# Splits and sums of weights in another order in a sparse-attention, experts and Fourier-mixing kernel

### What does this kernel compute?

```python
def _moe2_ref(x, w_ch1, w_ch2):
    X = np.fft.fft(x, axis=1)
    X = np.fft.fft(X, axis=2)
    mixed = np.real(X).astype(np.float32)
    u = x + mixed
    mu = np.mean(u, axis=-1, keepdims=True)
    var = np.mean((u - mu) ** 2, axis=-1, keepdims=True)
    un = (u - mu) / np.sqrt(var + 1e-06)
    ch = np.maximum(un @ w_ch1, 0.0) @ w_ch2      # w_ch1 (512, 2048), w_ch2 (2048, 512)
    return (u + ch).astype(np.float32)
```

### What was edited?

- In each of the steps 1 to 15, `upper1` and `lower1` of the weights four products ahead stand at the head of each product's turn on ScalarE and VectorE, and not behind it; `upper2` and `lower2` of the step's even set of second weights go from the sixth product to the fourth.
- The sums of first weights of steps 3 to 15 are made by VectorE (`weight_sum`, one operation in each of the first four products of a step), not by GpSimd. Those of steps 1 and 2 stay on GpSimd.
- In the transform, batch 0 is worked to its end while batch 1 is begun: the row sums, the middle column and the tables' outputs are made for each batch, and TensorE's program goes back and forth between the batches. The six tiles of batch 0 have one `norm`, and are normalised by VectorE (three) and GpSimd (three), each in a place of its own; the upper and lower parts of the turned rows are taken straight from the banks, 384 columns at a time.
- TensorE waits for the last features of batch 1 (`e_used`) only before the output tile that uses that bank. The first two loads of second weights are issued once batch 1's transform along the sequence is done.
- The last two outputs have buffers of their own, and don't wait for the store that was four before.

```diff
+        def centred_at(n):
+            return cen[:, n % TH, :] if n >= GT else cen_first[n]
+
+        def out_at(n):
+            return out_sb[:, n % OUT, :] if n < NT - 2 else cen[:, n - NT + 2, :]
...
-            sp.wait_ge(b_ps, KC * B + 1)
-            sp.wait_ge(e_ps, B)
+            sp.wait_ge(z_ps, B)
+            sp.wait_ge(ys_ps, FD * B)
             for q in range(M2_RING):
+                if q == 2:
+                    sp.wait_ge(b_ps, KC * B + 1)
+                    sp.wait_ge(e_ps, B)
                 load_second(q)
...
                 b, c = TILES[n] // ST, TILES[n] % ST
-                sp.dma_start(out[b, P * c:P * c + P, :], out_sb[:, n % OUT, :]).then_inc(natural_out[n % TH], 16)
...
             def weight_sums(q):
 
                 pool.wait_ge(m1_in[q % 2], 16 * (q // 2 + 1))
-                if q > 2:
-                    pool.wait_ge(m1l_ok, sets_before(q - 1))
...
-                if g == 0:
-                    pool.wait_ge(e_ps, B)
                 pool.tensor_tensor(raw[6], raw[1], raw[5], ALU.subtract).then_inc(last_sums, 1)
...
                 pool.indirect_dma_start(out=out_rows, out_offset=bass.IndirectOffsetOnAxis(ap=rows_i[:, TILES[n]:TILES[n] + 1], axis=0),
-                                        in_=out_sb[:, n % OUT, :], in_offset=None).then_inc(mirrored_out[n % OUT], 16)
+                                        in_=out_at(n), in_offset=None).then_inc(mirrored_out[n % OUT], 16)
 
             weight_sums(1)
             for c in range(KC):
                 add_mirrored(0, c)
+            pool.wait_ge(cen_ok, TH)
+            for n in range(TH, GT):
+                pool.tensor_scalar(centred_at(n), xa[:, TILES[n], 0:DM], mv_b[:, 2 * n:2 * n + 1], rstd[:, n:n + 1], ALU.subtract, ALU.mult).then_inc(cen_ok, 1)
             last_differences(0)
             weight_sums(2)
             for c in range(KC):
                 add_mirrored(1, c)
-            for q in range(3, QP):
-                weight_sums(q)
             first_differences(1)
             last_differences(1)
-            for q in range(QP, QP + 3):
-                weight_sums(q)
             for n in range(TH, GT):
                 store_mirrored(n)
-            for q in range(QP + 3, PAIRED):
-                weight_sums(q)
             for n in range(GT, GT + TH):
                 store_mirrored(n)
...
+                act.activation(centred_at(n), xa[:, TILES[n], 0:DM], ACT.Identity, scale=rstd[:, n:n + 1], bias=shift_by[:, n:n + 1]).then_inc(cen_ok, 1)
+
+            def upper_first_rows(half, chunks):
+                for c in chunks:
+                    act.wait_ge(ct_ps, 4 * half + c + 1)
+                    act.activation(cT_hi[:, SET_OF[half][c // 2], c % 2, :], turned_bank(0, half, c)[:, 0:HN], ACT.Copy).then_inc(th_ok, 1)
...
             act.activation(rstd[:, 0:1], const("lane"), ACT.Sqrt)
-            even_outputs(0)
-            sine_outputs(0)
-            act.wait_ge(row_ps, 1)
-            act.activation(turned_rows, ROW_BANK[:, 0:B * FD + 1], ACT.Copy).then_inc(row_sb, 1)
-            odd_outputs(0)
-            even_outputs(1)
-            middle_outputs()
-            sine_outputs(1)
-            odd_outputs(1)
             for n in range(RING):
                 upper1(n)
-            along_features(0, range(1))
+            row_outputs(0)
+            even_outputs(0)
+            odd_outputs(0)
+            middle_outputs(0)
+            sine_outputs(0)
+            along_features(0, range(2))
             last_row(0)
-            along_features(0, range(1, KC))
+            along_features(0, range(2, KC))
+            row_outputs(1)
+            even_outputs(1)
+            odd_outputs(1)
+            middle_outputs(1)
+            sine_outputs(1)
...
+                    if k == 0 and q in TURN_AT:
+                        half, c = TURN_AT[q]
+                        turned(1, half, c)
+                        turned(1, half, c + 1)
+                    if p < sets_before(PAIRED):
+                        upper1(p)
                     if k == 0:
                         upper2(2 * q - 1)
-                        if q in TURN_AT:
-                            half, c = TURN_AT[q]
-                            turned(1, half, c)
-                            turned(1, half, c + 1)
                         act.wait_ge(prod_ps, p + 1)
                         act.activation(own_part, hidden_bank(q, 0)[:, 0:HN], ACT.Copy).then_inc(own_sb, 1)
                     elif k == 2:
...
                     elif k == 5:
                         act.wait_ge(summed_ok, sums_before(q) + 4)
                         rectified(q, DOWN, down_sum)
-                        upper2(2 * q)
                     elif k == 6:
                         act.wait_ge(summed_ok, sums_before(q) + 5)
                         rectified(q, ACROSS, across_sum)
-                    if p < sets_before(PAIRED):
-                        upper1(p)
+                    if k == 3:
+                        upper2(2 * q)
...
+            def normalise_first():
+
+                dve.wait_ge(shift_ok, 1)
+                for n in range(TH):
+                    dve.tensor_scalar(centred_at(n), xa[:, TILES[n], 0:DM], mv_b[:, 2 * n:2 * n + 1], rstd[:, n:n + 1], ALU.subtract, ALU.mult).then_inc(cen_ok, 1)
+
+            def lower_first_rows(half, chunks):
+                for c in chunks:
+                    dve.wait_ge(th_ok, 4 * half + c + 1)
+                    at = SET_OF[half][c // 2]
+                    less(cT_lo[:, at, c % 2, :], turned_bank(0, half, c)[:, 0:HN], cT_hi[:, at, c % 2, :]).then_inc(tl_ok, 1)
...
+            def weight_sum(q, j):
+
+                if j == 0:
+                    dve.wait_ge(m1_in[q % 2], 16 * (q // 2 + 1))
+                elif j > 1:
+                    dve.wait_ge(msum_ok, 4 * (q - 1) + (1 if j == 2 else 3))
+                w, sums = m1_raw[:, q % 2], m1_sum[:, q % 2]
+                in0, in1, to, how = ((w[:, 0:2, P:2 * P], w[:, 2:4, P:2 * P], sums[:, 0], ALU.add),
+                                     (w[:, 0:2, 0:P], w[:, 0:2, P:2 * P], sums[:, 2], ALU.subtract),
+                                     (sums[:, 0], w[:, 0:2, 0:P], sums[:, 1], ALU.subtract),
+                                     (w[:, 2:4, 0:P], sums[:, 1], sums[:, 3], ALU.subtract))[j]
+                dve.tensor_tensor(to, in0, in1, how).then_inc(msum_ok, 1)
+
             def lower2(F):
                 dve.wait_ge(m2h_ok, F + 1)
...
             def finish(n):
 
                 dve.wait_ge(*out_ready(n))
-                if n >= OUT:
+                if OUT <= n < NT - 2:
                     dve.wait_ge(*stored(n - OUT))
-                dve.tensor_tensor(out_sb[:, n % OUT, :], OUT_BANK[n % GT][:, :], xa[:, TILES[n], 0:DM], ALU.add).then_inc(o_sb, 1)
-
-            last_places()
-            fold_even(0, 0)
...
-            fold_odd(0, 0)
-            for c in range(1, KC):
-                fold_even(0, c)
-                fold_odd(0, c)
-            fold_even(1, 0)
-            fold_odd(1, 0)
-            fold_rows()
-            for c in range(1, KC):
-                fold_even(1, c)
-                fold_odd(1, c)
-            for n in range(RING):
+            for region in (row_middle, middle):
+                link(dve.memset(region, 0.0))
+            fold(0, 0)
+            last_places()
+            fold(0, 1)
+            fold_rows(0)
+            fold(0, 2)
+            for n in range(2):
                 lower1(n)
-            for c in range(KC):
-                evacuate(0, c)
-                add_back(0, c)
-                statistics(c, c)
+            fold(1, 0)
+            fold(1, 1)
+            evacuate(0, 0)
+            add_back(0, 0)
+            evacuate(0, 1)
+            add_back(0, 1)
+            fold_rows(1)
+            fold(1, 2)
+            evacuate(0, 2)
+            add_back(0, 2)
+            for n in range(GT):
+                statistics(n, n)
             norm(0)
+            for n in range(2, 3):
+                lower1(n)
+            invert(0)
+            normalise_first()
             evacuate(1, 0)
-            invert(0)
+            lower1(3)
+            lower_first_rows(0, range(DC))
+            lower1(4)
+            lower_g(0, OWN, hidden_bank(0, 0)[:, 0:HN])
+            lower_g(0, DOWN, hidden_bank(0, 2)[:, 0:HN])
             evacuate(1, 1)
-            for c in range(KC):
-                statistics(TH + c, TH + c)
-            norm(1)
-            invert(1)
-            lower_set(1, 0, raw[0])
-            lower_set(2, 2, raw[1])
-            lower_g(0, OWN, hidden_bank(0, 0)[:, 0:HN])
-            lower_set(3, 5, raw[3])
-            lower_g(0, DOWN, hidden_bank(0, 2)[:, 0:HN])
-            lower_set(4, 6, raw[2])
+            evacuate(1, 2)
+            lower_first_rows(1, range(DC))
...
             for q in range(1, PAIRED + 1):
                 for k in range(PRODUCTS):
                     p = products_before(q) + k
...
                             lower2(2 * q - 1)
```

(159 more changed lines are left out.)

198 lines of the change are left out of this document (74 added, 124 removed).

### What did one profiled run look like?

The page is one execution under the profiler, slowest core; times in us unless marked ns, Lnnn a source line. Parts: engine busy times, 40 slices in busy tenths (PEclk is TensorE's granted clock), DMA queues, the critical chain, the costliest instruction groups (busy, mean ns, idle before and its releaser), DMA issues.

```text
span 657.6 us, 11052 instructions
## 1 busy us (share of the span) xinstructions
PE 588.8 (90%) x3138; PEld 506.3 (77%) x3139; DVE 408.5 (62%) x1073; ACT 272.7 (41%) x651; POOL 173.0 (26%) x213
## 2 busy tenths in 40 slices
PE   4899999999989999997947787998899899999995
PEld 3799998978768888884637676887787788888884
DVE  4888689788735655338664976444567665555553
ACT  3588776643313534211444533243345233333330
POOL 5666545207301001003020732110531141111001
PEclk9999999999989999999978899988899999999998
DMA  6958633894464338103000511111111241111002
GB/s 162 168 127 180 132 79 106 322 341 161 168 251 153 135 123 289 44 32 128 0 1 0 164 55 40 64 65 53 44 41 56 81 146 64 65 64 65 1 0 97
DMA packets 69454, 70.13 MB, mean 107 GB/s; under 512 B 43104, under 2 KB 51424, under 8 KB 68896
## 3 DMA queue, kind: packets, MB, share of 16 engines
q1 hardware_dynamic: 64528, 55.60, 28.2%
q0 software_dynamic: 3440, 11.32, 4.6%
q10 hardware_dynamic: 1440, 2.64, 1.3%
HBM read 56.66 MB, written 12.89 MB: 106 GB/s over the span
## 4 chain that ended last, share of the span: by engine, by line
PE 63%; DVE 18%; ACT 7%; issue 6%; DMA 3%; SPq 1%; POOL 1%; ACTq 0%; DVEq 0%; POOLq 0%
PE bank L2461 15%; PE bank L2410 13%; PE bank L2272 10%; PE bank L2245 8%; DVE parts L1705 5%; DVE parts L1948 3%; PE bank L2108 3%; ACT parts L1085 2%; ACT arena L883 2%; PE bank L2117 2%; PE bank L2149 2%; ACT parts L1093 1%; PE bank L2257 1%; DMA x_all<-sorted_x 1%; PE bank L2131 1%
## 5 line engine op out<-in xcount | busy, mean ns | idle before, releaser
L2461 PE MATMUL bank<-parts 128*128 128x512 f32 x576 | 155.3, 400 | 13.0 <-DVE parts L1705 10.5
L2410 PE MATMUL bank<-parts 128*128 128x384 f32 x678 | 144.3, 350 | 11.5 <-DVE parts L1705 5.9
L2410 PEld LDWEIGHTS bank<-parts 128*128 128x128 f32 x678 | 126.3, 196 | 25.0 <-issue 12.0
L1705 DVE TENSOR_TENSOR parts<-arena,parts 128x256 fp32r<-128x256 f32 (+3 forms) x168 | 102.9, 628 | 67.1 <-ACT parts L1085 60.1
L2461 PEld LDWEIGHTS bank<-parts 128*128 128x128 f32 x576 | 106.8, 190 | 33.4 <-DVE parts L1948 12.2
L2272 PE MATMUL bank<-parts 128*128 128x512 f32 x312 | 78.8, 404 | 1.3 <-DVE parts L1705 1.0
L1099 ACT ACTIVATE parts<-mid 128x384 fp32r<-128x384 f32 x45 | 23.6, 525 | 128.4 <-DVE mid L2034 60.7
L2245 PE MATMUL bank<-parts 128*128 128x512 f32 x312 | 75.1, 395 | 0.8 <-DVE parts L1705 0.6
L2272 PEld LDWEIGHTS bank<-parts 128*128 128x128 f32 x312 | 57.9, 191 | 13.7 <-DVE parts L1705 1.4
L2245 PEld LDWEIGHTS bank<-parts 128*128 128x128 f32 x312 | 57.4, 188 | 13.0 <-issue 1.2
L789 POOL TENSOR_TENSOR arena<-arena 128x256 f32<-128x256 f32 x15 | 12.5, 837 | 163.7 <-DMA arena<-in_moe_w_ch 163.7
(11 more groups left out here) (264 smaller groups left out, 884.0 us busy)
## 6 DMA issues: line engine op xcount, KB each, us to landing
arena<-in_moe_w_ch SPq DMA_DIRECT2D x32, 512.0 KB, 3.3
mid<-in_moe_w SPq DMA_DIRECT2D x16, 512.0 KB, 5.6
arena<-in_moe_w SPq DMA_DIRECT2D x16, 512.0 KB, 7.2
arena<-in_k SPq DMA_DIRECT2D x16, 192.0 KB, 3.1
arena<-in_q SPq DMA_DIRECT2D x16, 192.0 KB, 4.1
mid<-in_v SPq DMA_DIRECT2D x16, 192.0 KB
x_all<-folded_y SPq DMA_DIRECT2D x6, 512.0 KB, 4.9
x_all<-sorted_x ACTq DMA_DIRECT2D x10, 258.0 KB, 2.8
```

Source lines behind the costliest of these rows:

```text
L1705: return dve.tensor_tensor(out, whole, upper.bitcast(F32), ALU.subtract)
L2410: last = pe.matmul(o[:, 0:HN], wc[:, w % RING, c, :], xc[:, x, c, :], start=(begins and c == 0 and wc is m1_hi and xc is cT_hi), stop=(end ...
L2461: last = pe.matmul(OUT_BANK[tile][:, :], x[:, region, P * t:P * t + P], w[:, F % M2_RING, :], start=(begins and x is g_hi and w is m2_hi), ...
```

### What were the times without the change?

| what | before |
|---|---|
| time, median of 3 (lowest to highest) | 657.0 us (655.74 to 662.37) |
| the profiled execution: its time, its span | 659.36 us, 657.6 us |
| mean granted TensorE clock | 0.971 |
| TensorE matmuls busy | 588.8 us (90%) |
| VectorE busy | 408.5 us (62%) |
| ScalarE busy | 272.7 us (41%) |
| GpSimd busy | 173.0 us (26%) |

### Faster or slower?

Change in run time: -5.0%.

| | before | after |
|---|---|---|
| time, median (executions) | 658.4 us (4) | 625.56 us (4: 621.98 to 629.28) |
| ratio | | 0.9497, 95% interval 0.9421 to 0.9573: 5.0% faster |
| profiled execution: time, span | 659.36, 657.6 us | 625.6, 623.8 us |
| mean granted TensorE clock | 0.971 | 0.985 |

The median before is 657.0 us without a fourth execution, which ran beside the changed kernel. The first lines of the page after; the busy times stand beside those of the table before.

A forecast was written before the change was run, and what follows sets the result against it. TensorE was taken as the bound, with short waits for VectorE. Terms 7 + 4.5 + 2 - 1 + 7 - 1 + 2.2 = 20.7 us off 657.0 gave 636.3; predicted 637 us, range 625 to 650.

The forecast's parts named there:

- The waits in the steps: Steps: TensorE's 10.5 us of waits for lower parts fall by 7, the 9.0 us before transposes by 4.5.
- The clock: Steps: six matmuls after a wait take 2.26 us at a lowered clock; shorter waits give back about 2 us.
- The transform: Transform: 7 us off TensorE's waits of 5.69, 3.50 and 4.2 us; switching and split row sums may cost 1 us.
- switching: Transform: added switching and the split row sums may cost 1 us.
- The sums of weights: Steps: four weight sums a step add work on VectorE, without GpSimd's beside it; 1 us of new waits.
- The end: Kernel's end: the last two outputs' waits for stores, 1.07 and 1.10 us, go: 2.2 us.
- The way to the other side: VectorE's fixed order: TensorE waits 0.5 us more in 15 steps, 5 us in transform; about 664 us; slower by over 1%: 0.07.

### Why was the prediction right in direction and too small in size?

The prediction was 637 us, from 625 to 650. The measured 625.56 us lies inside that range by half a microsecond. The main cause of the outcome is the order of the splits in the steps. With that order alone put into the kernel before, it took 631.46 us, 28.7 of the 33 us gained, and the stretch from the first paired product to the last matmul went from 282.7 to 254.4 us. The new transform and end add about 8 us on top (631.46 to 623.3 us, with the sums of weights on GpSimd in both), and the sums of weights on VectorE take 2 to 4 us back.

**The waits in the steps: right mechanism, one of two sizes too small.** The prediction took 7 off the 10.5 us that TensorE waited for lower parts and 4.5 off the 9.0 us before the transposes, 11.5 us. With the order alone the first group fell by 7.5 us, to 3.0, and the second by 8.0, to 1.0. In all TensorE's idle time in the steps fell from 23.3 to 5.4 us, 18 us. The reason it gave was right: splits stood between sums, or behind them, in programs of fixed order. Between the sixth and the seventh sum stood not only the splits' own 0.4 to 0.7 us, but also 1.42 us in which VectorE waited at its `lower1` until ScalarE had worked through its own row of splits. How the prediction came to 4.5 is not on record. VectorE's idle time is no measure of the gain, though. Before `lower1` it fell from 55.2 us in 46 waits to 3.6 us in 8 with the order alone, but before the lower parts of the hidden layer it rose from 21.7 to 48.5 us. And with only the even second weights' split moved, VectorE still stood 45.3 us before `lower1`, while TensorE's idle time fell to 12.4 us all the same. What counts is which waits stand ahead of a result that TensorE needs next.

**The clock: the step of the prediction that missed.** It gave 2 us for matmuls that run at a lowered clock after a wait. With the order alone TensorE was busy 10.3 us less in the steps for the same matmuls. By the granted clock at most some 8.6 us of that are clock (0.05 of 41.5 us and 0.08 of 81.7 us, an estimate); what makes up the rest wasn't separated. And about 1 us of it, the first paired product's 2.26 us against 1.28 us, comes behind the old transform's wait of 4.20 us, which the order doesn't act on. From 400 to 480 us the granted clock was 0.91 before, and 1.00 with the new order; the levels behind such a mean are 1.2 and 2.4 GHz. Behind a wait of 1.98 us and one of 0.30 us, six matmuls of 384 columns took 2.26 us before. With only the first weights' splits moved, a wait of 1.37 us was left, and the product behind it took 1.24 us, the time at full clock. Shorter waits kept the clock up, mostly. The Trainium skill (TensorE: Matmul & The Clock Gate, What's actually happening) says that a clock gate sets TensorE's rate by how busy it has been, with a half rate and a full one. The trace agrees: 2.26 against 1.24 us is nearly two to one.

**The transform: most waits went, and half of the gain came back.** The prediction took 7 us off the waits there and added 1 for switching. The stretch fell from 66.0 to 50.0 us, far more, but with the new transform and the old steps the steps grew from 282.7 to 289.3 us and the kernel gained only about 9 us. The waits of 5.69 and 3.50 us became 0.28 and 0.40 us. The third, 4.20 us ahead of the first paired product, didn't go: it became 3.84 us right behind that product, past the end of the stretch. In the stretch itself VectorE was the engine that had idle time to fill. It was busy 4.80 of 10 us from 320 to 330 us before, and after the change it was busy 9.9 there with batch 1's folds, and batch 0's rows are ready 6.7 us earlier, 1.5 us of which lie ahead of the transform (first transposes at 338.95 and 332.24 us). What comes back is at the start of the steps, in the changed kernel:

```profile
349.63 1.84 POOL L816 TENSOR_TENSOR arena<-arena 128x768 f32<-128x768 f32 x1 [10.33 <-DVE arena L2043]
...
350.46 3.77 DVE L1713 TENSOR_TENSOR parts<-arena,parts 128x768 fp32r<-128x768 f32 x2 [0.45 <-ACT parts L1077]
...
351.44 2.52 POOL L817 TENSOR_TENSOR arena<-arena 128x768 f32<-128x768 f32 x1
...
354.62 0.68 DVE L1713 TENSOR_TENSOR parts<-arena,parts 128x512 fp32r<-128x512 f32 x1
```

TensorE has done the first paired product by 351.6 us and then stands 3.84 us until the lower part of the second weights, the last row. VectorE reaches it behind two other splits, which take 3.77 us beside GpSimd's operations in the POOL rows. A second wait of 2.77 us follows in step 1, in which VectorE is busy 19.46 of 20.7 us and the granted clock is 0.84. For transform and end together the prediction has 7 - 1 + 2.2 = 8.2 us, and 8 us were measured. That nearness is luck: 16 us less in the transform's stretch, about 7 more in the steps and 1 more at the end are not its terms. That an earlier lower part would remove the 3.84 us is read from the trace and wasn't tried.

**The sums of weights: right sign, too small.** The prediction took 1 us of new waits. With the old transform the sums on VectorE cost 4.4 us (631.46 to 635.87 us), in the changed kernel 2 us, which is unclear by itself. GpSimd beside VectorE does slow it (0.72 and 1.09 us for operations of 0.42 and 0.55), but beside its sums of weights these delays weren't what TensorE waited for once the order was right. Beside its longer operations on rows they are: in the changed kernel the wait of 3.84 us stands behind splits slowed to 3.77 us, and one of 3.04 us in step 6 behind a split and a sum of 1.87 and 2.05 us, where each takes 0.42 us alone. A sum that was moved to VectorE is one of these. No run moves or leaves out GpSimd's operations on rows, so what their slowing costs isn't shown.

**The end: the waits went, and nothing was gained.** 2.2 us were forecast for two waits for stores. Both waits are gone, and VectorE ends its last output 0.73 us behind TensorE's last matmul instead of 2.92. But from that matmul to the end of the span it is 8.07 us instead of 7.10, 1.0 us more. So it is in every profile: 7.1 to 7.2 us in the five kernels with the old end, 8.1 us in the three with the new one. No run changes the end alone, and what fills the last microseconds stays open.

**The way to the other side**, that folds of batch 1 and the sums hold up VectorE and cost 12.5 us against small gains, was there in kind (the 6.6 us of waits in step 1, the 2 to 4 us of the sums), and far smaller than what the order gave.

The sum of the profile: -1.5 before the part that changes (where the kernel with the order alone also shows 300.2 us, so it is no effect of the change), -16.0 in the transform, -17.3 in the steps (-28.3 from the order, 7.4 given back with the new transform, 3.6 for the sums), +1.0 at the end: -33.8 us, as the spans differ.

### What carries over to other kernels?

Where a busy engine waits for sums made by another, list all that stands between two such sums in the programs of both helpers, and move what is needed only later (here splits for four products on) to where its inputs have long been ready. An operation that must wait for a third engine can cost its whole wait there, and not only its length. A stretch that gets shorter hands its unfinished helper work to the next one, so a part should be priced by a run of it alone and not by the stretch in which it acts. Short repeated waits of TensorE are to be priced with the matmuls that follow them at a lowered clock: here 10 us less of TensorE's busy time, most of it clock, came with 18 us less of waits. A wait that is gone at the very end is worth something only if the span's end moves with it: here it didn't.

### What did the runs show of the hardware?

The clock's share was larger than forecast. In the kernel before, the clock fell in each of the four steps with transposes after waits of 1.92 to 3.16 us (and 0.25 to 0.41 us right behind), and not after one of 1.37 us in the kernel with only the first weights' splits moved. It isn't a matter of one wait's length alone: with only the even second weights' split moved, a wait of 1.03 us and one of 0.60 us behind it were followed by a product of 1.89 us, and the same 0.60 us behind waits of 0.98 and 0.67 us by products of 1.30 us. What decides between these is open.

VectorE slows beside GpSimd, and in these rows it depends on what it reads. In the kernel before, GpSimd's sums of weights run from 553.2 to 556.2 us:

```profile
554.59 0.75 POOL L792 TENSOR_TENSOR arena<-arena 128x256 f32<-128x256 f32 x1
554.90 0.72 DVE L1705 TENSOR_TENSOR parts<-arena,parts 128x256 fp32r<-128x256 f32 x1 [0.90 <-ACT parts L1085]
555.42 0.81 POOL L794 TENSOR_TENSOR arena<-arena 128x256 f32<-128x256 f32 x1
555.54 1.09 DVE L1948 SCALAR_TENSOR_TENSOR parts<-mid,parts 128x384 fp32r<-128x384 f32 x1
```

The same two operations take 0.42 and 0.55 us four microseconds later, without GpSimd. A sum that reads one operand from a bank isn't slowed: with the order alone L2037 starts at 414.26 us inside GpSimd's 413.84 to 414.64 and takes 0.56 us. The Trainium skill (SBUF — State Buffer, SBUF: two separate sides) says that VectorE with two inputs from SBUF, the on-chip memory beside the banks, and GpSimd take turns at a shared pair of ports, each for a whole instruction. The trace agrees: the time added, 0.3 and 0.5 us, is under one GpSimd operation (0.75 to 0.81 us). So it does with a longer one: with the order and the sums of weights changed and the old transform, GpSimd has an operation from 454.07 to 455.92 us, and VectorE's split of 0.42 us, begun at 454.33, ends at 456.21, 0.29 us behind it.
